# Causal scores in 64x64 pieces, odd heads with their two halves of a chunk exchanged

### What does this kernel compute?

```python
def _attn_ref(q, k, v):                       # B=2, H=8, S=768, D=64
    gamma = 1.0 - 2.0 ** (-5.0 - np.arange(H))
    scale = 1.0 / np.sqrt(D)
    for t in range(S):
        state = gamma[None, :, None, None] * state + np.einsum('bhd,bhe->bhde', k[:, :, t], v[:, :, t])
        y[:, :, t] = scale * np.einsum('bhd,bhde->bhe', q[:, :, t], state)
    return y

def _moe_ref(x, w_in, w_out, alpha):          # 1536 tokens, d_model 512, d_ff 2048
    h = x @ w_in
    g = np.maximum(h, 0.0) + alpha * np.minimum(h, 0.0)
    return g @ w_out

def _moe2_ref(x, w_in, w_out, a, b):
    h = x @ w_in
    P = a[0] + a[1] * h + a[2] * h*h + a[3] * h*h*h
    Q = 1.0 + np.abs(b[0]) * np.abs(h) + np.abs(b[1]) * h*h
    return (P / (Q + 1e-06)) @ w_out
```

### What does the change do?

- Scores: where a 64-row product gave all 128 keys against all 128 tokens of a head, two 64x64 pieces now give 64 keys each: one against all 128 tokens, one against the later 64 alone. The quarter that the mask clears is left out; DVE sets both scores banks to zero once, at the start. A unit has 16 matmuls in place of 8.
- Odd heads have the two halves of the chunk's keys exchanged in k and v (rows 0 to 63 hold the later tokens), so that the short piece of even heads falls in PSUM rows 64 to 127 and that of odd heads in rows 0 to 63. Their mask and their decay table are turned in the same way; the table through two small loads on ACT's queue and one copy by DVE ahead of the first scaling of k.
- Loads: k is one load of the even heads, issued by ACT, and two of the odd heads, 64 tokens each, issued by SyncE. v is three loads, all SyncE's.
- Weights: the loads of w_out blocks 0 and 1 and w_in block 4 move behind the last v; ACT's copies `wo_hi(0)` and `wo_hi(1)` move from behind units 10 and 11 to behind unit 11; POOL takes `wo_lo(0)` ahead of `split_in(4)`.

```diff
--- before.py
+++ after.py
@@ -77,9 +77,10 @@
             probs = ab("probs", [P, 2, H * P])
             state = ab("state", [P, 2, PAIRS * D])
             token_decay = ab("token_decay", [P, 2 * H])
+            turned_decay = ab("turned_decay", [P, PAIRS])
             decay_step = ab("decay_step", [P, 2 * H])
             ident = ab("ident", [P, P])
-            mask = ab("mask", [P, P])
+            mask = ab("mask", [P, 2, P])
         w_out = sb("w_out", [P, NF, 2, HB], F32R)
         with ExitStack() as over:
             def ob(name, shape, dt=F32R):
@@ -144,6 +145,15 @@
         def table(c, half):
             return table_ps[:, bass.ds(c * 2 * H + half * H, H)].rearrange("t (j p) -> t j p", j=2).unsqueeze(3).to_broadcast([P, 2, PAIRS, D])
 
+        def by_heads(ap):
+
+            return ap.rearrange("s (h e d) -> s h e d", e=2, d=D)
+
+        def by_tokens(src, u, first, last, odd):
+
+            t0 = u // 2 * P
+            return src[u % 2, :, t0 + first:t0 + last, :].rearrange("(h e) s d -> s h e d", e=2)[:, :, odd, :]
+
         def token_half(half):
             return slice(half * TT // 2, (half + 1) * TT // 2)
 
@@ -186,6 +196,8 @@
 
         consts_loaded = sem("consts_loaded")
         decay_loaded = sem("decay_loaded")
+        turned_loaded = sem("turned_loaded")
+        scores_cleared = sem("scores_cleared")
         step_loaded = sem("step_loaded")
         consts_made = sem("consts_made")
         b1_made = sem("b1_made")
@@ -289,11 +301,22 @@
                 sp.wait_ge(scaled, 2 * u - 3)
                 load(q, raw_q[:, u % 2, :], u).then_inc(q_loaded[u % 2], 16)
 
+            def load_k_turned(u):
+
+                if u > 1:
+                    sp.wait_ge(scaled, 2 * u - 2)
+                dst, landed = by_heads(raw_k[:, u % 2, :]), k_loaded[u % 2]
+                sp.dma_start(dst[0:D, :, 1, :], by_tokens(k, u, D, P, 1)).then_inc(landed, 16)
+                sp.dma_start(dst[D:P, :, 1, :], by_tokens(k, u, 0, D, 1)).then_inc(landed, 16)
+
             def load_v(u):
 
                 if u > 2:
                     sp.wait_ge(y_done, u - 2)
-                load(v, vt[:, u % 3, :], u).then_inc(v_loaded[u % 3], 16)
+                dst, landed = by_heads(vt[:, u % 3, :]), v_loaded[u % 3]
+                sp.dma_start(dst[:, :, 0, :], by_tokens(v, u, 0, P, 0)).then_inc(landed, 16)
+                sp.dma_start(dst[0:D, :, 1, :], by_tokens(v, u, D, P, 1)).then_inc(landed, 16)
+                sp.dma_start(dst[D:P, :, 1, :], by_tokens(v, u, 0, D, 1)).then_inc(landed, 16)
 
             def load_in(s):
 
@@ -374,23 +397,25 @@
             sp.dma_start(token_decay[:, :], decay[:, 0:2 * H]).then_inc(decay_loaded, 16)
             for u in range(2):
                 load(q, raw_q[:, u, :], u).then_inc(q_loaded[u], 16)
+                load_k_turned(u)
             for u in range(2):
                 load_v(u)
 
             load_q(2)
+            load_k_turned(2)
             load_v(2)
             load_q(3)
+            load_k_turned(3)
             for u in range(4, UNITS):
                 load_q(u)
-                if u == UNITS - 1:
-                    load_in(4)
+                load_k_turned(u)
                 load_v(u - 1)
                 if 6 <= u < 10:
                     load_in(u - 6)
-                elif u == 10:
-                    load_wo(0)
-                    load_wo(1)
             load_v(UNITS - 1)
+            load_wo(0)
+            load_in(4)
+            load_wo(1)
             load_in(5)
 
             sp.dma_start(alpha_sb[:, :], alpha.rearrange("(f p) -> p f", p=P),
@@ -473,11 +498,14 @@
             def load_k(u):
                 if u > 1:
                     act.wait_ge(scaled, 2 * u - 2)
-                act.dma_start(raw_k[:, u % 2, :].rearrange("p (h d) -> p h d", d=D),
-                              k[u % 2, :, u // 2 * P:(u // 2 + 1) * P, :].rearrange("h s d -> s h d")
-                              ).then_inc(k_loaded[u % 2], 16)
+                dst, landed = by_heads(raw_k[:, u % 2, :]), k_loaded[u % 2]
+                act.dma_start(dst[:, :, 0, :], by_tokens(k, u, 0, P, 0)).then_inc(landed, 16)
 
             load_k(0)
+            for half in range(2):
+                act.dma_start(turned_decay[half * D:(half + 1) * D, :],
+                              decay[(1 - half) * D:(2 - half) * D, H:2 * H].rearrange("t (h e) -> t h e", e=2)[:, :, 1],
+                              allow_slow_non_contiguous=True).then_inc(turned_loaded, 16)
             act.dma_start(decay_step[:, :], decay[P - 1:P, 0:2 * H].to_broadcast([P, 2 * H])
                           ).then_inc(step_loaded, 16)
             load_k(1)
@@ -526,8 +554,8 @@
                     evac_T(u + 2, u % 2)
                 if u + 4 < UNITS:
                     load_k(u + 4)
-                if u >= UNITS - 2:
-                    wo_hi(u - (UNITS - 2))
+            wo_hi(0)
+            wo_hi(1)
 
             act.wait_ge(consts_loaded, 48)
             act.wait_ge(one_made, 1)
@@ -756,9 +784,14 @@
         def _(dve):
             def scale(u, c, r):
 
-                for half, (src, dst, loaded) in enumerate(((raw_q, qs, q_loaded),
-                                                           (raw_k, ks, k_loaded))):
-                    dve.wait_ge(loaded[r], 16 * c + 16)
+                for half, (src, dst, loaded, count) in enumerate(((raw_q, qs, q_loaded, 16),
+                                                                  (raw_k, ks, k_loaded, 48))):
+                    dve.wait_ge(loaded[r], count * c + count)
+                    if u == 0 and half == 1:
+                        dve.wait_ge(turned_loaded, 32)
+                        nc.vector.tensor_copy(table_ps[:, H:2 * H].rearrange("t (h e) -> t h e", e=2)[:, :, 1],
+                                              turned_decay[:, :]).then_inc(table_made, 1)
+                        dve.wait_ge(table_made, 2)
                     nc.vector.tensor_tensor(
                         dst[:, r, :].rearrange("t (p j d) -> t j p d", j=2, d=D),
                         src[:, r, :].rearrange("t (j p d) -> t j p d", j=2, d=D), table(c, half), ALU.mult
@@ -768,14 +801,14 @@
                 for j, ps in enumerate((s_even_ps, s_odd_ps)):
                     dve.wait_ge(scores_done, 2 * u + (j + 1))
                     nc.vector.tensor_tensor(
-                        probs[:, r, j * PAIRS * P:(j + 1) * PAIRS * P].rearrange("p (h t) -> p h t", t=P),
-                        ps[:, :].rearrange("p (h t) -> p h t", t=P),
-                        mask[:, :].unsqueeze(1).to_broadcast([P, PAIRS, P]), ALU.mult
+                        probs[:, r, j * PAIRS * P:(j + 1) * PAIRS * P].rearrange("p (h g t) -> p h g t", g=2, t=P),
+                        ps[:, :].rearrange("p (h g t) -> p h g t", g=2, t=P),
+                        mask[:, :, :].unsqueeze(1).to_broadcast([P, 2, 2, P]), ALU.mult
                     ).then_inc(probs_ready, 1)
 
             def next_table(c):
 
-                dve.wait_ge(table_made, c + 1)
+                dve.wait_ge(table_made, c + 2)
                 nc.vector.tensor_tensor(table_ps[:, bass.ds(c * 2 * H + 2 * H, 2 * H)],
                                         table_ps[:, bass.ds(c * 2 * H, 2 * H)], decay_step[:, :],
                                         ALU.mult).then_inc(table_made, 1)
@@ -795,6 +828,8 @@
                 scale(u, c, r)
 
             nc.vector.memset(one_eps[:, :], 1.0 + 1e-6).then_inc(one_made, 1)
+            for ps in (s_even_ps, s_odd_ps):
+                nc.vector.memset(ps[:, :], 0.0).then_inc(scores_cleared, 1)
             dve.wait_ge(decay_loaded, 16)
             nc.vector.tensor_copy(table_ps[:, 0:2 * H], token_decay[:, :]).then_inc(table_made, 1)
             dve.wait_ge(table_made, 1)
@@ -809,9 +844,9 @@
             scale(1, 0, 1)
             for c in range(2, CHUNKS - 1):
                 next_table(c)
-            dve.wait_ge(consts_made, 5)
+            dve.wait_ge(consts_made, 7)
             mask_scores(0, 0)
-            dve.wait_ge(table_made, CHUNKS)
+            dve.wait_ge(table_made, CHUNKS + 1)
             scale_again(2, 1, 0)
             for u in range(UNITS):
                 if u in TILE0_UNITS:
@@ -1047,13 +1082,18 @@
         def _(pool):
             pool.memset(zero[:, :], 0.0).then_inc(consts_made, 1)
             pool.memset(ident[:, :], 0.0).then_inc(consts_made, 1)
-            pool.memset(mask[:, :], 1.0).then_inc(consts_made, 1)
+            pool.memset(mask[:, :, :], 1.0).then_inc(consts_made, 1)
             pool.wait_ge(consts_made, 3)
             pool.affine_select(out=ident[:, :], in_=ident[:, :], compare_op=ALU.not_equal, fill=1.0,
                                base=0, pattern=[[-1, P]], channel_multiplier=1).then_inc(consts_made, 1)
 
-            pool.affine_select(out=mask[:, :], in_=mask[:, :], compare_op=ALU.is_ge, fill=0.0,
+            pool.affine_select(out=mask[:, 0, :], in_=mask[:, 0, :], compare_op=ALU.is_ge, fill=0.0,
```

(22 more changed lines are left out.)

### What did one profiled run look like?

One profiled execution on the slowest core, in us unless ns is written; L12 is line 12 of the kernel. 1 busy time (PEld: TensorE's weight loads), 2 busy tenths in 40 slices (PEclk: granted clock), 3 DMA queues, 4 the chain that ended last, 5 costly groups with the idle time before them and its releaser, 6 DMA issues.

```text
span 574.3 us, 8658 instructions
## 1 busy us (share of the span) xinstructions
PE 566.8 (99%) x3079; PEld 470.3 (82%) x3079; DVE 354.6 (62%) x493; ACT 374.1 (65%) x656; POOL 303.4 (53%) x239
## 2 busy tenths in 40 slices
PE   8999999999999999999999999999999999999997
PEld 7888788888888888888788888888888888888885
DVE  4765589843788787865545654554754545655544
ACT  3554354332766777765447888787787787787874
POOL 0033666723464555610004677677677677676773
PEclk9999999999999999999999999999999999999999
DMA  9998433132254555548789400000100000100002
GB/s 187 222 234 170 130 92 109 55 93 74 79 185 146 189 167 183 159 152 267 234 251 358 161 1 1 2 0 1 73 1 1 0 0 1 73 2 0 1 0 74
DMA packets 81158, 59.25 MB, mean 103 GB/s; under 512 B 42592, under 2 KB 67424, under 8 KB 81120
## 3 DMA queue, kind: packets, MB, share of 16 engines
q1 hardware_dynamic: 68496, 55.61, 33.1%
q10 hardware_dynamic: 12624, 3.15, 3.0%
HBM read 43.02 MB, written 15.73 MB: 102 GB/s over the span
## 4 chain that ended last, share of the span: by engine, by line
PE 95%; DMA 2%; DVE 1%; ACT 1%; issue 0%; POOL 0%; SPq 0%; POOLq 0%; ACTq 0%
PE bank L1357 22%; PE bank L1227 20%; PE bank L1270 13%; PE bank L1211 10%; PE bank L1212 10%; PE bank L1213 10%; PE bank L1158 2%; PE bank L1147 2%; PE bank L1198 2%; DMA kept_w<-w_parts 2%; PE bank L1190 1%; PE bank L1170 1%; PE bank L1280 1%; PE bank L1376 1%; DMA staged<-in_moe_w_in 1%
## 5 line engine op out<-in xcount | busy, mean ns | idle before, releaser
L1227 PE MATMUL bank<-g_hi,w_out 128*128 128x512 f32 x384 | 123.6, 389 | 0.9 <-DVE g_lo L918 0.9
L1357 PE MATMUL bank<-w_out,g_hi 128*128 128x512 f32 x376 | 115.8, 389 | 0.0
L1109 POOL TENSOR_TENSOR upper<-upper,hsq 128x512 f32<-128x512 f32 x48 | 62.3, 1298 | 87.2 <-ACT upper L707 87.2
L970 DVE SCALAR_TENSOR_TENSOR bank<-bank,guess 128x512 f32<-128x512 f32 (+1 forms) x49 | 33.7, 689 | 108.1 <-ACT guess L717 108.1
L1211 PE MATMUL bank<-x_hi,w_in 128*128 128x512 f32 (+1 forms) x256 | 99.9, 390 | 0.1
L1212 PE MATMUL bank<-x_lo,w_in 128*128 128x512 f32 (+1 forms) x256 | 99.6, 389 | 0.0
L1213 PE MATMUL bank<-x_hi,w_in 128*128 128x512 f32 (+1 forms) x256 | 99.6, 389 | 0.0
L1227 PEld LDWEIGHTS bank<-g_hi,w_out 128*128 128x128 f32 x384 | 72.1, 188 | 16.3 <-DVE g_lo L918 1.4
L1357 PEld LDWEIGHTS bank<-w_out,g_hi 128*128 128x128 f32 x376 | 70.6, 188 | 14.6
L1121 POOL TENSOR_TENSOR g_lo<-g,g_hi 128x512 fp32r<-128x512 f32 x47 | 60.7, 1291 | 35.3 <-ACT g_hi L653 35.3
L1227 PE MATMUL bank<-g_lo,w_out 128*128 128x512 f32 x192 | 74.7, 389 | 0.0
(11 more groups left out here) (128 smaller groups left out, 1045.2 us busy)
## 6 DMA issues: line engine op xcount, KB each, us to landing
staged<-in_moe_w_in SPq DMA_DIRECT2D x48, 256.0 KB, 3.9
staged<-in_moe_w_out SPq DMA_DIRECT2D x32, 256.0 KB, 3.3
kept_w<-w_parts SPq DMA_DIRECT2D x16, 512.0 KB, 3.1
w_out<-kept_w SPq DMA_DIRECT2D x16, 512.0 KB, 5.4
raw_k<-in_k ACTq DMA_DIRECT2D x12, 256.0 KB, 5.5
raw_q<-in_q SPq DMA_DIRECT2D x12, 256.0 KB, 5.8
vt<-in_v SPq DMA_DIRECT2D x12, 256.0 KB, 6.5
out<-staged SPq DMA_DIRECT2D x11, 256.0 KB, 2.2
```

The lines of the kernel that those rows point to most:

```text
L970: nc.vector.scalar_tensor_tensor(out=d, in0=d, scalar=1.0 + 1e-6, in1=r, op0=ALU.add, op1=ALU.mult).then_inc(residue, 1)
L1109: pool.tensor_tensor(upper[:, f % 2, :], upper[:, f % 2, :], hsq[:, :], ALU.mult).then_inc(p_half, 1)
L1227: last = nc.tensor.matmul(ps[m][:, :], w_out[:, out_slot(f), a_, m * P:(m + 1) * P], (g_hi, g_lo)[c_][:, parts, :], start=start and n == 0 ...
L1357: last = nc.tensor.matmul(out_ps[m][:, :], lhsT, rhs, start=f == 0 and i == 0, stop=(close or f == NF - 1) and i == 2)
```

### What were the times without the change?

| | before |
|---|---|
| median of 3 runs | 576.13 us (575.74 to 576.42) |
| the profiled execution's own time | 576.03 us |
| its span | 574.3 us |
| PE busy | 566.8 us (99%) |
| DVE / ACT / POOL busy | 354.6 / 374.1 / 303.4 us |
| granted TensorE clock | 1.0 of full speed in every slice |
| scores (L1158), 192 matmul instructions | 13.9 us, 1.09 us of the chain per unit |
| outputs from scores (L1198), 192 | 13.1 us |
| outputs from the state (L1190), 160 | 6.7 us |
| key-value products (L1170), 160 | 6.5 us |
| one load of k, of q, of v (256 KB), issue to landing | 5.5, 5.8, 6.5 us |

### What did the forecast say?

The prediction took TensorE to bound the attention. Scores -0.7, start +0.3 and handover +0.5 us summed to +0.1 us, no change: 576.2 us, range 573.8 to 578.8.

### Faster or slower?

Slower: a run takes 1.4% more time than it did.

The changed kernel took 583.85 us (median of 4 runs, 582.77 to 586.0), the kernel before 575.98 us: a ratio of 1.0136, 95% interval 1.0116 to 1.0157. It is slower. I had forecast no change, 576.2 us, with 578.8 us as the upper end.

The account below looks back on a forecast made before the run.

Parts of the forecast that it names:

- TensorE bounds the attention: Attention, steady part: units follow on TensorE every 4.2 us without a gap, so score time gained or lost counts for 12 units.
- the weights moved behind the last v to relieve the queue: SyncE's load queue: moving weight loads behind the last v was expected to relieve it; no size given.
- The new scores take 1.03 us a unit: Attention scores on TensorE: 1.03 us a unit in place of 1.09, 0.06 us saved a unit, 0.7 us in all.
- 0.90 by columns: Attention scores: 0.90 us a unit if matmul time goes by columns; columns alone would give 574.6 us for the kernel.
- 1.19 by instructions: Attention scores: 1.19 us a unit if matmul time goes by the number of instructions, 32 in place of 16.
- The start costs 0.3 us: Kernel start: the first scaling of k waits for the copied table and three loads in place of one, 0.3 us more.
- The handover to the first layer costs 0.5 us: After attention: two ACT copies of w_out blocks back to back before DVE's first nonlinearity; TensorE waits about 0.5 us more.
- It ends slower if k lands late behind q and v: Attention loads: half of k queues behind q and v on SyncE; if late, its transposes stall, giving 579 us.
- my 0.3 us a unit: Attention, if k lands late: a stall of 0.3 us in each of ten units, giving 579 us.

### Why was the prediction wrong?

**The main cause.** The change gave SyncE six attention loads a unit in place of two. Issues of such loads took 0.59 to 0.62 us when they followed each other, and up to 1.8 us when held up, so from one v to the next SyncE took 3.9 to 5.9 us, where TensorE needs a v every 3.94. v was issued late, TensorE waited 6.4 us for it (some 2.6 us of that because parts of v also took longer than usual to land), and after the longest wait (3.7 us) ran at about half clock, which cost 3.1 us more. Undoing only the cut of the loads (and with it the exchange of the odd heads' rows), and keeping all the rest of the change, brought 583.85 us down to 576.66, the level of the kernel before (ratio 1.0008). Cutting the loads alone, in the kernel before, took it from 575.98 to 581.98 us. And twelve loads of 4 bytes a unit, put into the same queue of the kernel before, gave 587.26 us and 6.2 us of waits for v: occupied issue time does it without any data to speak of. Four such loads a unit, which leave the queue room, changed nothing (575.86 us).

**The sum of the change**, from the two profiles, up to the end of the last scores, which moved from 55.50 to 63.88 us (+8.4). Scores 12 times 0.26 us less: -3.1. Waits for v: +6.4. The lower clock: +3.1. Other waits of TensorE: +1.4 (0.8 of it ahead of the second unit's outputs, whose masking DVE ended at 16.57 us, having waited 1.8 us for a q). After each of the three shorter waits for v the key-value products took 0.69 us in place of 0.47: +0.7. These come to the 8.4 us but for rounding. The handover added 0.5, and a further 1.1 us of the span's 10.0 came later, 0.8 of it in TensorE's waits for the low parts that DVE makes of the dense layers' nonlinear values (`g_lo`, 1.7 in place of 0.9 us).

This is the sum of the slowest of the four executions, 586.0 us, with a mean granted clock of 0.994. The other three, at 582.77 to 584.4 us, had 0.996 and 0.997, so in them the clock cost less; their waits were not recorded.

**Step by step.**

- *TensorE bounds the attention, so each unit's scores count in full; the sum had no term for the time that SyncE needs to issue.* This is the step that failed. It was right of the kernel before, and no longer true of the one after: up to 44.69 us the chain of the kernel after ran in large part over SyncE's issues and the landings of q and v, and TensorE waited 6.4 us for v. The queue even ate the gain: with the cut loads and the old scores the kernel took 581.98 us, with the whole change, faster scores included, 583.85. I looked at how long loads take to land and at how much slack k had, and never added up how long SyncE takes to issue them. The trace of the kernel before had the numbers: an issue of q took 0.37 us at the least and 0.50 in the median, one of v 1.16 in the median. Six issues of 0.37 to 1.16 us are 2.2 to 7.0 us, against a unit of 4.2. It was a reason for a range that reached well above 579 us. I also counted on the weights moved behind the last v to relieve the queue; it had no pause up to 54.96 us.
- *The new scores take 1.03 us a unit, 0.7 us saved in all.* Wrong size, right sign: 0.83 us, 3.1 us saved. Neither of my bounds (0.90 by columns, 1.19 by instructions) held. 32 instructions in 0.83 us are 26 ns each. In the first layer a matmul of 512 columns takes 0.23 us; at that rate 128 columns take some 57 ns and 64 columns 29 ns, and sixteen of each one after another would take about 1.4 us (an estimate). Pieces on different quarters of the array must have overlapped; no run here shows it directly. The Trainium skill states in "TensorEngine Tiling (Array Packing)", section "Key Properties", that tiles operate independently and can run matmuls in parallel. The trace agrees, with 0.83 us against the estimated 1.4.
- *The start costs 0.3 us.* The first scaling of k did start 0.39 us later (6.84 against 6.45 us), but the first scores did not (8.92 against 9.07 us), so in this profile the term was nothing on the path. In the kernel with whole loads, where the decay table's load landed 5.0 us after its issue, the scaling began 0.96 us later (7.41) and the scores 0.4.
- *The handover to the first layer costs 0.5 us.* Right: ACT's two copies took 1.04 us in place of 0.52 in front of DVE's first nonlinearity, which began 6.64 us after the last scores in place of 6.10.
- *It ends slower if k lands late behind q and v.* The right queue and the wrong victim. k stands in front of v in SyncE's order, so v paid; and behind the longest stall the clock fell, which my 0.3 us a unit had no room for.

**What the runs say of remedies that look natural.** Giving the two turned halves of k to ACT took away every wait for v and still made 587.18 us: ACT's copy of the state stood behind its issues, and TensorE waited 7.3 us for it. The Trainium skill, in "DMA: Bandwidth & Descriptors", section "Issuing engines are not separate DMA queues", says that issuing from several engines saves only the time to initiate a DMA, "which is usually small relative to the DMA itself". For one DMA the trace agrees: an issue took 0.6 us, the transfer of a part of v some 3.2 us. But issues of one queue come one after another, and six of them filled a unit.

**What stays open.** With whole v and cut k the kernel took 579.59 us: four issues a unit, and a weight block, still left 3.5 us of waits for v, with issues held up to 2.7 us. What decides how long an issue is held was not isolated. And with all loads whole the ten runs spread from 574.21 to 578.02 us around no gain. The profiled execution, the fastest of them, ended its last scores 1.4 us earlier than before (54.09 against 55.50); where the other runs lost that gain was not seen. Why the last parts of v that TensorE waited for landed later than their median (up to 5.25 against 3.6 us) is not known either. The move of the weights behind the last v was not tried by itself.

### What carries over to other kernels?

Before a transfer is cut into pieces, add up the issue times of the queue that will carry them, per round of the loop, and compare that with the round: a queue of DMA issues works in order like an engine, and it can become the one that bounds. Take the issue time from the trace for loads of that kind when they follow each other (0.62 us here, not the 0.37 us of a lone one or the 0.26 us of a tiny one), and treat it as a lower bound, for some were held up to 2.7 us. Then look how long ahead of its use each load is issued: that lead shrank here from 7.1 to 1.7 us before the longest wait. Moving issues to an engine that computes is no escape when its copies stand behind them, and waits of TensorE can cost clock on top: behind those of 3.7 and 2.0 us it ran for 7 and 3.6 us at about half clock, though behind one of 2.6 us in the kernel with twelve tiny loads it kept 1.0.

### What did the runs show of the hardware that I had not expected?

- Issue time did not go by size among loads of rows: 64, 128 and 256 KB all took 0.59 to 0.62 us back to back. A load of 4 to 16 bytes took 0.25 to 0.26 us. What stood just ahead mattered: in the kernel with twelve tiny loads an issue of q or v right behind a tiny one mostly took 0.39 us, and a tiny one right behind v 0.43 us.
- 64x64 pieces with 64 and 128 columns, 32 instructions, took 0.83 us, 26 ns each, under the 37 ns that 16 instructions with 128 columns on 64x64 quarters took elsewhere in the same kernel.
- One gap of 3.7 us on TensorE was followed by 7 us at a granted clock of 0.54, and one of 2.0 us, in the kernel with the cut loads alone, by 3.6 us at 0.50 to 0.60. In the kernel with v loaded whole four waits for v, 3.5 us in all and at most 1.5 us each, left the clock at 1.0. So did waits of 2.6 and 1.9 us for v in the kernel with twelve tiny loads, where a wait of 1.9 us for q had been followed by 0.5 (16 to 20 us). The length of one wait does not decide it alone; what does was not isolated.
